# Attention with two MLPs: where the row factors are transposed and copied

**Profiler page.** One profiled execution on the slowest core, in us unless ns is written; L12 is line 12 of the kernel. 1 busy time (PEld: TensorE's weight loads), 2 busy tenths in 40 slices (PEclk: granted clock), 3 DMA queues, 4 the chain that ended last, 5 costly groups with the idle time before them and its releaser, 6 DMA issues.

```text
span 1026.7 us, 13936 instructions
## 1 busy us (share of the span) xinstructions
PE 1010.9 (98%) x5184; PEld 818.8 (80%) x5184; DVE 630.0 (61%) x1170; ACT 320.1 (31%) x744; POOL 173.6 (17%) x255
## 2 busy tenths in 40 slices
PE   6999999999999999999999999999999999999998
PEld 3776666678888888888998888888888888888897
DVE  4888888888664344434455566755655655555565
ACT  5999999985222101201212223001000100100000
POOL 6577878770000000000000000000000000000000
PEclk8999999999999999999999999999999999999999
DMA  5344344312330000000000232000000100100010
GB/s 185 125 155 134 130 144 154 115 44 74 103 103 1 1 1 1 0 0 0 1 1 1 63 102 82 21 1 25 17 0 0 41 0 0 41 0 0 0 42 21
DMA packets 22162, 49.50 MB, mean 48 GB/s; under 512 B 5200, under 2 KB 5344, under 8 KB 22112
## 3 DMA queue, kind: packets, MB, share of 16 engines
q1 hardware_dynamic: 21968, 48.84, 14.4%
q10 hardware_dynamic: 144, 0.00, 0.0%
HBM read 44.04 MB, written 4.79 MB: 48 GB/s over the span
## 4 chain that ended last, share of the span: by engine, by line
PE 85%; ACT 7%; DVE 5%; POOL 1%; issue 1%; DMA 0%; POOLq 0%; DVEq 0%; ACTq 0%
PE ps L601 38%; PE ps L615 19%; PE ps L623 19%; ACT prob L748 3%; PE ps L486 2%; DVE x_all L1054 2%; PE ps L525 1%; PE ps L557 1%; ACT x_low L754 1%; PE ps L531 1%; DVE pt_lo L1021 1%; DVE neg_max L1007 1%; ACT phi_exp L796 1%; PE ps L489 1%; DVE x_all L1061 1%
## 5 line engine op out<-in xcount | busy, mean ns | idle before, releaser
L601 PE MATMUL ps<-x_hi,w 128*128 128x512 f32 (+1 forms) x1280 | 362.7, 368 | 0.0
L601 PEld LDWEIGHTS ps<-x_hi,w 128*128 128x128 f32 x1280 | 232.8, 188 | 40.8
L601 PE MATMUL ps<-x_lo,w 128*128 128x512 f32 (+1 forms) x640 | 235.4, 368 | 0.0
L615 PE MATMUL ps<-h_hi,w 128*128 128x512 f32 (+1 forms) x640 | 181.2, 368 | 0.0
L623 PE MATMUL ps<-w,h_hi 128*128 128x512 f32 x576 | 177.7, 390 | 0.0
L601 PEld LDWEIGHTS ps<-x_lo,w 128*128 128x128 f32 x640 | 120.7, 189 | 20.1
L615 PEld LDWEIGHTS ps<-h_hi,w 128*128 128x128 f32 x640 | 116.1, 189 | 19.9
L1098 DVE CAST h_hi<-act_tmp 128x512 fp32r<-128x512 f32 (+1 forms) x160 | 64.0, 400 | 110.5 <-PE ps L615 58.6
L843 ACT ACTIVATE act_tmp<-ps 128x512 f32<-128x512 f32 (+1 forms) x80 | 44.4, 556 | 276.8 <-PE ps L601 276.8
L623 PEld LDWEIGHTS ps<-w,h_hi 128*128 128x128 f32 x576 | 107.2, 188 | 21.5
L615 PE MATMUL ps<-h_lo,w 128*128 128x512 f32 (+1 forms) x320 | 117.7, 368 | 0.0
(11 more groups left out here) (122 smaller groups left out, 1152.8 us busy)
## 6 DMA issues: line engine op xcount, KB each, us to landing
nat<-nat_in SPq DMA_DIRECT2D x16, 768.0 KB, 4.4
qk<-qk_t SPq DMA_DIRECT2D x15, 608.0 KB, 4.4
stage<-w_in SPq DMA_DIRECT2D x32, 256.0 KB, 2.7
stage<-w_out SPq DMA_DIRECT2D x32, 256.0 KB, 3.0
out<-rows_out SPq DMA_DIRECT2D x18, 256.0 KB, 2.1
r_rows<-r_dram SPq DMA_DIRECT2D x32, 128.0 KB, 2.7
r_rows<-r_dram SPq DMA_DIRECT2D x32, 16.0 KB, 2.6
qk<-qk_t SPq DMA_DIRECT2D x1, 352.0 KB, 5.0
```

The costliest lines, as they stand in the source:

```text
L601: mm = pe.matmul(ps[:, bank:bank + width], w[:, n, wp, 0, cols], xp[:, m, 0:width], start=(m == 0 and part == 0), stop=(m == KM - 1 and pa ...
L615: mm = pe.matmul(ps[:, Y_AT + 512 * m:Y_AT + 512 * m + width], w[:, n, wp, 1, cols], hp[:, n % 2, 0:width], start=(n == 0 and part == 0), ...
```

**Timings so far.**

| what | value |
|---|---|
| time, median of 3 runs | 1027.25 us (1025.92 to 1027.73) |
| profiled execution, its own time | 1028.52 us |
| its span in the profile | 1026.7 us |
| TensorE (PE) busy | 1010.9 us, 98% |
| VectorE (DVE) busy | 630.0 us, 61% |
| ScalarE (ACT) busy | 320.1 us, 31% |
| GpSimd (POOL) busy | 173.6 us, 17% |
| share of the chain that ended last | PE 85%, ACT 7%, DVE 5%, POOL 1%, issue 1% |

**Computes.**

```python
scores = scale * np.matmul(q, k.transpose(0, 1, 3, 2))      # causal mask, minus the row's maximum
a = np.exp(scores)
a /= a.sum(-1, keepdims=True) + 1e-09
local = np.matmul(a, v)
q_p = phi(q)                                                # phi(x) = elu(x) + 1
mem_out = np.einsum('bhsd,bhde->bhse', q_p, M_prev) / mem_norm
g = 1.0 / (1.0 + np.exp(-beta))[None, :, None, None]
attn = g * mem_out + (1 - g) * local
x = elu(x @ w_in) @ w_out                                   # 2304 x 512, hidden 2048
h = x @ w_in2
out = (h * clip(h + 3, 0, 6) / 6) @ w_out2
```

**Modification.** In TensorE's loop the transpose of R moves behind the first product with the values of the second head. In ScalarE's loop the copy of R moves behind the second exponential of row tile 3. It holds for all pairs but the last, which has code of its own.

```diff
@@ tensor, the loop over pairs
                 if is_pair(g - 2):
                     first_values(g - 2, 0)
+                    first_values(g - 2, 1)
                     turn(g - 2, R)
-                    first_values(g - 2, 1)
                     turn(g - 2, C11)
                     turn(g - 2, C2)
@@ scalar, the loop over pairs
                 if is_pair(g - 2):
                     exp_rows(g - 2, 3, 0)
+                    exp_rows(g - 2, 3, 1)
                 if is_pair(g - 3):
                     round_chunk(g - 3, R)
-                if is_pair(g - 2):
-                    exp_rows(g - 2, 3, 1)
-                if is_pair(g - 3):
                     round_chunk(g - 3, C11)
                     round_chunk(g - 3, C2)
```

**Predicted.** The prediction took TensorE's gapless chain, continued by ScalarE's copy of C3, as the bound. C2's wait adds at most 0.25 us a pair, 3.5 us over some 14 pairs, taken as 3 us: 1030.2 us, range 1027.4 to 1031.8 us.

**Outcome.** New time over old: 1.0016, so close to no change.

The changed kernel took 1028.55 us (median of 16 runs, 1027.69 to 1029.39) against 1026.96 us for the kernel before in the same comparison (16 runs, 1025.76 to 1027.73). The ratio is 1.0016, 95% interval 1.0009 to 1.0023: slower by 1.6 us, between about 0.9 and 2.4 us.

The account below looks back on a forecast made before the run.

Parts of the forecast that it names:

- C2's wait: C2's transposes on TensorE would wait for ScalarE's copy of the row factors and end at 138.40 instead of 138.15 us.
- No gain at the scores behind C2: The 0.17 us before the score matmuls' loads was taken as no wait for the second exponential, so nothing is gained.
- the rival that had a gain there, at 1025.2 us: Score matmuls really wait for the second exponential; 0.15 us a pair removed, C2 loses nothing; chance of faster 0.10.
- Nothing behind them absorbs this: C2's delay would reach the pair's period, 0.25 us at most, as ScalarE already waits 0.19 us for C3's transposes.
- off the chain: Filling ScalarE's 0.34 us wait gains nothing: the C11 copy, at 137.86 us, can't start before its transposes end at 137.72 us.
- The likeliest case: The whole kernel slower, chance 0.66, against 0.24 for within 0.2% and 0.10 for faster.
- a restart that overlaps in part: Part of the 0.22 us start of C2's transposes after their wait may overlap, so 3 us was taken instead of 3.5 us.

**Why the prediction was right in part and wrong in part.**

**The main cause.** TensorE transposes a pair's probabilities in chunks, here C11, C2 and C3 in this order, with scores of the next pair between C2 and C3. The chunks take turns in two PSUM banks: C2 reuses the bank of the row factors, and C3 that of C11. The changed kernel is 1.6 us slower (0.9 to 2.4 us) because C2's transposes now wait for ScalarE's copy of the row factors. That costs 0.25 us of TensorE's chain in each pair (0.69 us for a step of 0.44 us). With this wait taken away and the order of the change kept, the step was 0.44 us again and the kernel took 1026.15 us instead of 1028.55 us. The loss is small because most of it falls into a wait that was there already. Before, C3's transposes waited for VectorE's split of C11, and took 0.40 us of the chain; now TensorE comes to them after the split has ended, and they take 0.23 us. Net, the period of a pair went from 14.07 to 14.14 us where the chain was read, and 13 periods together took 0.79 us more.

**C2's wait: right, in sign and size.** The forecast had the copy of the row factors start 0.29 us before the end of C11's transposes, C2's loads 0.03 us after that end, and C2 finish 0.25 us late. The trace has the copy at 136.96 us and the loads at 137.28 us, with C11's transposes ending at 137.25 us, and 0.25 us more on the chain. The Trainium skill (TensorE: Matmul & The Clock Gate, Step-by-step: what each phase is for) says that TensorE can pull a weight load ahead of matmuls still in flight, so that the two overlap. The traces agree: in the full queue of before C2's loads began 0.27 us ahead of C11's last output (137.45 and 137.72 us) and the four transposes took 0.44 us, and with their loads held back behind the copy they took 0.66 us.

**No gain at the scores behind C2: right.** The forecast took the 0.17 us between the loads of the transposes and those of the scores for a gap of the queue and not for a wait for the second exponential. The scores took 0.63 us of the chain before and after, and the gap stayed 0.17 us with the exponential long done; the rival that had a gain there, at 1025.2 us, did not occur.

**"Nothing behind them absorbs this": wrong.** This is the step that failed. The forecast gave as its reason that ScalarE waits 0.19 us for C3's transposes. That shows that the end of C3 counts, but not that all of a delay at C2 arrives there. Between the two lay a wait: before, the split of C11 ended at 138.91 us and C3's loads began at 138.96 us, where TensorE's own work would have let them begin at about 138.78 us (0.07 us behind the mask's loads at 138.71 us, as in the changed kernel). The chain shows it too: four transposes in a full queue took 0.44 us, and C3's two took 0.40 us. Of the 0.25 us lost at C2, 0.17 us vanished in this wait.

**ScalarE's idle time "is off the chain": wrong as well.** The forecast compared the copy of C11 (137.86 us) only with the end of its transposes (137.72 us), and did not follow it on to whom it releases. The copy, the split (138.35 to 138.91 us) and C3's loads (138.96 us) follow each other with 0.03 to 0.05 us between them: they were at the limit already, and the new order lets the copy start 0.10 us sooner, 0.04 us after the transposes. With ScalarE's order changed alone, the kernel took 1026.28 us against 1027.31 us before, ratio 0.9983 (0.9974 to 0.9992). With TensorE's order changed alone, which sends the copy of C11 the other way by 0.41 us, it took 1033.24 us. In the changed kernel itself this gain stays hidden, as C2's delay makes TensorE reach C3 after the split.

**The size.** The forecast had 3 us of loss and 1030.2 us; the measured 1028.55 us lies inside its range of 1027.4 to 1031.8 us, with about half of the loss. That it lies inside is owed to the width of the range, for the account had no term that gives time back. The likeliest case, slower by over 0.2%, did not come: 0.16%, with 0.23% at the upper end of its interval. The forecast also took 3.5 us down to 3 us for a restart that overlaps in part, and there was no such overlap: the 0.25 us came whole. The missing term is the 0.17 us a pair that C3's wait absorbs. What is left, 0.06 us (the mean of 13 periods) to 0.08 us (the chain), makes 0.9 to 1.2 us over the 15 pairs with the new order, an estimate that lies in the interval of 0.9 to 2.4 us. Against 27 later runs of the kernel before, at 1027.31 us, the changed kernel stands 1.2 us higher. What makes up the rest of the 1.6 us is not shown. The clock at the start, which differs from run to run, may be a part of it: among runs with the same mean granted clock the changed kernel's averages stand above those of the 27 runs by 0.97 us (at 0.995), 1.44 us (0.996) and 0.62 us (0.997), from 3 to 11 runs each, and by 2.07 us at 0.998, from one run and two.

**What to carry to other kernels.**

An engine's idle time ahead of an instruction says nothing about the instructions behind it: follow each to whom it releases, until one has slack, before calling a shift free. When a group on the chain takes longer for each instruction than an equal group beside it (0.40 us for two transposes, 0.44 us for four), it restarts behind a wait, and a delay put in ahead of it is absorbed up to that wait. A change that reorders two engines is best priced as two changes: here the ScalarE half alone took a pair from 14.07 to 13.99 us, and the TensorE half on top of it to 14.14 us, as it puts the copy that reads a bank right ahead of the transposes that write it next. The half that gains can be kept alone.

**What the runs showed of the hardware.**

In the order of before, the 9 x 128 ScalarE copy of the row factors held the engine for 0.17 us when it read PSUM, and for 0.22 us when it read a constant in SBUF instead; its own record is 0.27 us and 0.31 us. The 0.05 us more on the path over the copy and split of C11 to C3's loads made the period 0.05 us longer. The Trainium skill (Perfetto Trace Analysis, Optimizing Scalar/DVE Operations) gives ScalarE a data-access overhead of about 93 ns an instruction on SBUF and 51 ns on PSUM, as time that the engine is busy; the difference of 42 ns agrees with the 0.05 us here. The same section of the Trainium skill puts the profiled latency at about twice these figures; here the records differ by 0.04 us, not by 0.08 us.

The clock at the start differs between executions. In the profiled one of before TensorE stood idle for 1.85 us up to 13.56 us, waiting for an exponential; the granted clock was 2.4 GHz up to 13.5 us, 1.2 GHz from there to 23.7 us, in which TensorE was busy for 9.4 of 10.2 us, and 2.4 GHz after. From 10 to 25 us it averaged 0.66 of full speed there, 0.77 in the changed kernel, and 0.89 in the changed kernel with C2's wait taken away. The third pair then opened at 36.29, 35.40 and 34.01 us. These differences of 0.89 and 1.39 us are about as large as the whole effect of the change. For one program, the 27 runs of the kernel before had a mean granted clock over the whole run from 0.995 to 0.999, and took 1025.95 to 1028.30 us.
